# Block-diagonal attention for a pair of heads, in a kernel with two expert layers

## The chip, the core and the metric

The kernel runs on one core of a Trainium2 chip. The metric is the device time in microseconds (us). Three runs of the kernel before gave 758.82, 764.75 and 754.58 us, median 758.82. The profile is of one further execution of 762.52 us.

## The reference

Three computations in a row, all on float32 inputs and outputs. The change touches the first.

```python
# q, k, v: 4 batches x 8 heads x 768 positions x 64;  mem_k, mem_v: 8 rows per head
chunk, left_ctx, right_ctx = (32, 16, 8)
for c in range(768 // 32):
    q_c   = q[:, :, 32*c : 32*c + 32]
    k_ctx = k[:, :, max(0, 32*c - 16) : min(768, 32*c + 40)]     # v_ctx likewise
    k_full = concatenate([mem_k, k_ctx])                          # 8 + up to 56 keys
    scores = matmul(q_c, k_full.T) / 8
    a = exp(scores - max(scores));  a = a / (sum(a) + 1e-9)
    out[:, :, 32*c : 32*c + 32] = matmul(a, v_full)
x = out as [3072, 512]
# soft mixture: logits = x @ phi, softmax over tokens and over slots, 8 experts on 4 slots each
# top-2 mixture: noisy gate, each token through its two experts (512 -> 1024 -> 512), weighted sum
```

## The kernel before, in words

The program is written engine by engine. Each engine has its own ordered list of instructions, and semaphores order the engines against each other. SyncE (SP) issues the loads in the order of its list.

**Attention** runs over 16 pairs of heads, 4 per batch: the function `step(b, m)` of each engine is one pair, and the batches 1 and 2 are a hardware loop around four such steps. The number of a pair is `g`. A pair has 24 chunks of 32 queries. The two heads of a pair lie in partitions 0 to 63 and 64 to 127.

- SP: `load_qk` (L311) loads q and k two pairs ahead into one raw buffer each, `load_v` (L321) loads the windows of v into `vW` (double-buffered, keys in partitions), `load_memv` the memory values, `load_early` 1 MB of first-layer weights per step in the first three batches.
- POOL: `reorder` (L460, copy at L468) puts the two heads side by side, q and then k.
- PE: `turn_qk` (L556) transposes them. `scores` (L576) makes for each chunk and head one product: stationary operand 64 rows x 32 queries, streamed operand 64 rows x 64 keys from `kW`, where every chunk has its own copy of its 64 keys. After every second chunk `keep_clock` (L550) issues one 128x128 float16 product whose result nobody reads, the filler. `turn_a` transposes the weights, `attend` (L605) multiplies them with `vW` in the same form, fillers included. The order of a step is scores(g+1), turn q(g+2), turn a(g), turn k(g+2), attend(g).
- ACT: `copy_q`, then `copy_a`, then `exp` of the next pair, then `copy_k` (L891), which writes the memory keys (L894) and three overlapping pieces of every chunk's window (L904) into `kW`.
- DVE: `softmax` (two masks, maximum, subtraction, sum, reciprocal), `norm` (L1083), which divides and writes `x1`, and `spread_memv` (L1099), which writes the memory values and zeros over all 24 chunks of `vW` before v is loaded into it.

A float32 product is two MATMUL instructions in the trace, a float32 transpose is one.

After attention come the soft expert layer (L655 to L769), the routing, a scatter of token rows to a table sorted by expert (L522), and the last stage: 55 tiles of 128 rows, two float16 layers each (L822, L831), added to the output by indirect DMA (L531). When the last scores are done POOL issues the zeroing of the output; when the last attend is done SP begins to load the remaining weights.

## Time and profile before

| | |
|---|---|
| profiled execution | 762.52 us, span 760.8 us |
| PE busy | 642.0 us, 84% |
| DVE, ACT, POOL busy | 332.4, 228.0, 184.6 us |
| first scores start | 12.92 us |
| last scores done | 227.7 us |
| last normalisation of attention done | 242.5 us |
| DMA, mean over the span | 154 GB/s |

How to read it: PE is TensorE, PEld its loading of stationary operands, DVE VectorE, ACT ScalarE, POOL GpSimd. Durations of single matmuls overlap, so the time of a group is best taken from start to start. Granted clock (PEclk) 1.00 is TensorE's upper level of 2.4 GHz, 0.50 its lower one of 1.2 GHz. The DMA share is the mean busy share of the 16 DMA engines. The chain of waits is the chain of work that ended last, followed back.

### The profile page before, as it was taken

The page shows a single profiled execution, that of the slowest core. Times are in us where ns is not written, and L with a number is a line of the kernel's source. Part 1 is how long each engine was busy: PE and PEld are TensorE (multiplying, and loading weights), DVE is VectorE, ACT ScalarE, POOL GpSimd, SP SyncE. Part 2 cuts the span into 40 slices and gives each one's busy share as a digit, 9 for nine tenths or more (in the row PEclk, how much of TensorE's full clock was granted, in tenths as well). Part 3 has the DMA queues.
Part 4 walks back from the last instruction along what each step waited for, and adds up shares of the span by engine and source line. Part 5 has one row for each costly group of instructions (what it writes and reads, how often), then busy time and mean ns, then how long its engine had stood idle before and what let it go on. Part 6 is the DMA issues. An engine that isn't in the chain of part 4 may idle for free.

```text
span 760.8 us, 18972 instructions
## 1 busy us (share of the span) xinstructions
PE 642.0 (84%) x6916; PEld 357.9 (47%) x6917; DVE 332.4 (44%) x543; ACT 228.0 (30%) x616; POOL 184.6 (24%) x159
## 2 busy tenths in 40 slices
PE   5999999699998969766430899999989999999992
PEld 3566666366665526433100445445444545444441
DVE  2333334133434652156370465665555566531120
ACT  2422424042422220010020344443434443443341
POOL 2211101010102000004786032332332233322221
PEclk9998999599999989897655799999999999999997
DMA  7769677558539999999805836455454543343332
GB/s 154 221 163 187 173 193 182 160 139 194 93 60 308 106 317 395 397 408 409 313 10 124 175 42 152 58 137 120 79 139 62 120 78 52 44 52 41 43 48 33
DMA packets 120601, 117.51 MB, mean 154 GB/s; under 512 B 57600, under 2 KB 87088, under 8 KB 120544
## 3 DMA queue, kind: packets, MB, share of 16 engines
q1 hardware_dynamic: 109104, 93.80, 42.1%
q0 software_dynamic: 11440, 22.87, 19.8%
q8 instruction: 45, 0.74, 0.4%
q14 instruction: 12, 0.10, 0.1%
HBM read 91.79 MB, written 22.76 MB: 151 GB/s over the span
## 4 chain that ended last, share of the span: by engine, by line
PE 57%; DMA 21%; issue 10%; DVE 3%; SPq 3%; ACT 3%; POOL 0%; ACTq 0%; DVEq 0%; POOLq 0%
PE ps L831 21%; DMA out_dram<-logits,arena 9%; DMA out_dram<-comb,arena 9%; PE ps L553 9%; PE ps L587 7%; PE ps L616 7%; DMA arena<-in_moe_w_dram 3%; PE ps L572 3%; PE ps L822 2%; PE ps L655 2%; PE ps L732 1%; SPq L418 1%; SPq L433 1%; ACT arena L920 1%; PE ps L761 1%
## 5 line engine op out<-in xcount | busy, mean ns | idle before, releaser
L831 PE MATMUL ps<-arena 128*128 x1320 | 300.2, 381 | 4.3 <-issue 3.5
L831 PEld LDWEIGHTS ps<-arena 128*128 128x128 f16 x1320 | 125.8, 98 | 143.6 <-issue 11.4
L1385 DVE SCALAR_TENSOR_TENSOR arena<-ps,arena 128x1024 f16<-128x1024 f32 x55 | 67.3, 1224 | 171.4 <-ACT arena L998 171.4
L998 ACT ACTIVATE arena<-ps 128x512 f16<-128x512 f32 x110 | 59.7, 594 | 130.3 <-PE ps L822 130.3
L553 PE MATMUL ps<-ident 128*128 128x128 f16 x384 | 90.9, 237 | 0.6 <-issue 0.5
L587 PE MATMUL ps<-arena 64*32 64x64 f32 x1536 | 72.1, 248 | 11.1 <-issue 11.1
L531 POOL DMA_INDIRECT out_dram<-logits,arena x28 | 47.9, 1710 | 123.6 <-DMA out_dram<-comb,arena 75.1
L531 POOL DMA_INDIRECT out_dram<-comb,arena x27 | 47.8, 1770 | 115.5 <-DMA out_dram<-logits,arena 90.7
L616 PE MATMUL ps<-arena 64*32 64x64 f32 x1536 | 65.5, 228 | 5.2 <-ACT arena L920 5.0
L468 POOL COPY arena<-arena 128x768 f32<-128x768 f32 x32 | 26.5, 828 | 173.8 <-PE ps L572 156.1
L522 POOL DMA_INDIRECT slot_table<-arena,zeros x48 | 51.5, 1072 | 29.8 <-DVE zeros L1283 15.5
L886 ACT COPY arena<-ps 128x512 f32<-128x512 f32 (+1 forms) x32 | 14.6, 515 | 143.8 <-PE ps L572 143.8
L553 PEld LDWEIGHTS ps<-ident 128*128 128x128 f16 x384 | 37.0, 96 | 39.6 <-issue 8.8
L587 PEld LDWEIGHTS ps<-arena 64*32 64x32 f32 x1536 | 34.3, 113 | 27.4 <-issue 12.3
L793 PE MATMUL ps<-arena,soT 128*32 128x256 f32 x256 | 28.5, 479 | 19.1 <-issue 12.4
L1320 DVE TENSOR_REDUCE stat<-arena 128x1 f32<-128x2048 f32 x16 | 36.3, 2276 | 16.9 <-issue 16.9
L616 PEld LDWEIGHTS ps<-arena 64*32 64x32 f32 x1536 | 32.2, 105 | 21.5 <-issue 8.6
L1083 DVE TENSOR_TENSOR arena<-ps,stat 128x768 f32<-128x768 f32 (+1 forms) x16 | 15.3, 957 | 53.4 <-PE ps L616 53.4
L822 PEld LDWEIGHTS ps<-small,arena 128*128 x440 | 30.2, 98 | 17.3 <-issue 4.5
L822 PE MATMUL ps<-small,arena 128*128 128x128 f16 x440 | 35.6, 221 | 2.9 <-ACT small L990 2.8
L572 PE MATMUL ps<-ident,arena 128*128 128x128 f32 x192 | 34.1, 325 | 4.3 <-POOL arena L468 3.6
L1350 DVE SCALAR_TENSOR_TENSOR arena<-arena,stat 128x2048 f16<-128x2048 f32 x16 | 37.4, 2343 | 0.0
(212 smaller groups left out, 577.9 us busy)
## 6 DMA issues: line engine op xcount, KB each, us to landing
arena<-in_moe_w_dram SPq DMA_DIRECT2D x26, 2048.0 KB, 18.7
arena<-in_moe_w_dram SPq DMA_DIRECT2D x12, 1024.0 KB, 5.8
arena<-in_v_dram SPq DMA_DIRECT2D x32, 308.0 KB
out_dram<-zeros POOLq DMA_DIRECT2D x2, 3200.0 KB, 18.7
arena<-in_q_dram SPq DMA_DIRECT2D x16, 384.0 KB, 4.5
arena<-in_k_dram SPq DMA_DIRECT2D x16, 384.0 KB, 5.0
arena<-arena SPq DMA_DIRECT2D x16, 128.0 KB
slot_table<-trow POOLq DMA_DIRECT2D x1, 935.0 KB, 38.1
```

The lines of the kernel that those rows point to most:

```text
L522: pool.indirect_dma_start(out=table, out_offset=bass.IndirectOffsetOnAxis(ap=posi[:, kk, t:t + 1], axis=0), in_=crow[:, t, kk, :], in_offs ...
L531: pool.indirect_dma_start(out=out, out_offset=bass.IndirectOffsetOnAxis(ap=tab[:, i, ROW - 1:ROW].bitcast(I32), axis=0), in_=ysb[i % 2], i ...
L553: mm(ps[:, bank, 3 * P:4 * P], ident[:, :].bitcast(F16)[:, 0:P], ident[:, :].bitcast(F16)[:, 0:P], start=True, stop=True)
L572: last = nc.tensor.transpose(psT[x % 2][:, t * P:(t + 1) * P], src[:, (x % 2) * 4 + t, :], ident[:, :])
L587: last = mm(psS[j * Q:(j + 1) * Q, h, t, :], qT[i][lo:lo + 64, c * CHUNK:(c + 1) * CHUNK], kW[i][lo:lo + 64, c + 1, :], start=True, stop=True)
L616: last = mm(psO[j * Q:(j + 1) * Q, h, t, :], aT[lo:lo + 64, c * CHUNK:(c + 1) * CHUNK], vW[i][lo:lo + 64, c, :], start=True, stop=True)
L822: last = mm(psH[par][:, c // 4, (c % 4) * P:(c % 4 + 1) * P], Gs[:, bass.ds(expert, 1), c * P:(c + 1) * P].rearrange("p o n -> p (o n)"), ...
L831: last = mm(psY[par], hT[par][:, ph, c, :], W2[:, bass.ds(expert, 1), pw, c, :].rearrange("p o n -> p (o n)"), start=(c == 0 and ph == 0 a ...
L998: nc.scalar.activation(hT[par][:, 0, 4 * n:4 * n + 4, :].rearrange("p c n -> p (c n)"), psH[par][:, n, :], ACT.Relu).then_inc(relu_act, 1)
L1320: V.tensor_reduce(wmax[:, n:n + 1], raw2[k][:, n * HALF:(n + 1) * HALF], AX, ALU.max, apply_absolute_value=True).then_inc(w2_peak, 1)
L1350: last = V.scalar_tensor_tensor(out=lo, in0=raw2[k][:, n * HALF:(n + 1) * HALF], scalar=sclW, in1=hi, op0=ALU.mult, op1=ALU.subtract)
L1385: V.scalar_tensor_tensor(out=hT[i % 2][:, 1].rearrange("p c n -> p (c n)"), in0=psH[i % 2].rearrange("p a n -> p (a n)"), scalar=0.0, in1= ...
```

## The change

Both heads of a pair go into one product per chunk, with a contraction over all 128 partitions. The streamed operand holds head 0 in one half of its columns and partitions, head 1 in the other, and zeros elsewhere, so that the heads don't mix. `keep_clock` is gone with all its calls. k lies once, with padding on both sides, in `kB`, and a chunk reads its window from it; the memory keys lie in `mkB` and are multiplied six times per pair, for 128 queries at a time. q and k have one buffer each. v goes to `vB`, 128 columns per chunk. The memory values are spread by POOL in two copies, no longer by DVE. Zeros are written once at the start.

```diff
-        vW = [at(3, i * 24 * D, 24 * D).rearrange("p (c d) -> p c d", d=D) for i in range(2)]
-        qT = [at(3, 6144 + i * HP, HP) for i in range(2)]
-        kW = [at(11, i * (CH + 2) * KEYS, (CH + 2) * KEYS).rearrange("p (c k) -> p c k", k=KEYS)
-              for i in range(2)]
+        PADDED = LEFT + S + RIGHT
+        vB = [at(3, i * CH * P, CH * P).rearrange("p (c n) -> p c n", n=P) for i in range(2)]
+        mkB = at(3, 2 * CH * P + 2 * HP, 2 * P).rearrange("p (h n) -> p h n", h=2)
+        kB = at(11, 0, 2 * PADDED).rearrange("p (h n) -> p h n", h=2)
+        qT = at(11, 2 * PADDED, HP)
...
             def load_v(b, m):
-                sp.wait_ge(memv_spread, g + 1)
+                if not (isinstance(b, int) and b == 0 and m < 2):
+                    sp.wait_ge(pv_done, g - 1)
                 for h in range(2):
                     lo = h * 64
+                    own = slice(lo, lo + D)
                     for dst, src in (
-                            (vW[i][lo + NM:lo + KEYS, 1:CH - 1, :],
+                            (vB[i][lo + NM:lo + KEYS, 1:CH - 1, own],
...
             load_qk(0, 1)
+            sp.wait_ge(vb_zeroed, 1)
             load_v(0, 0)
...
             def reorder(b, m):
                     pool.wait_ge(done, (g + 1) * 16)
+                    if n == 0 and not first:
+                        pool.wait_ge(memv_spread, g if isinstance(b, int) and b == 0 and m < 3 else g - 1)
...
+            def spread_memv(b, m, after):
+                g, i = b * PPB + m, m % 2
+                if isinstance(b, int) and b == 0 and m < 2:
+                    if m == 0:
+                        pool.wait_ge(vb_zeroed, 1)
+                else:
+                    pool.wait_ge(pv_done, g - 1)
+                pool.wait_ge(memv_loaded[i], (b * (PPB // 2) + m // 2 + 1) * 32)
+                pool.wait_ge(k_ordered, after)
+                pool.sem_inc(pool_passed, 1)
+                nc.gpsimd.tensor_copy(vB[i][0:NM, :, 0:D],
+                                      mvn[i][0:NM, :].unsqueeze(1).to_broadcast([NM, CH, D])
+                                      ).then_inc(memv_half, 1)
+                pool.wait_ge(memv_half, g + 1)
+                pool.sem_inc(pool_passed, 1)
+                nc.gpsimd.tensor_copy(vB[i][64:64 + NM, :, D:2 * D],
+                                      mvn[i][64:64 + NM, :].unsqueeze(1).to_broadcast([NM, CH, D])
+                                      ).then_inc(memv_spread, 1)
...
             with pool.Fori(1, B) as b:
                 for m in range(PPB):
                     reorder(b, m)
+                    spread_memv(*((b, m - 1) if m else (b - 1, PPB - 1)), b * PPB + m + 1)
+            spread_memv(B - 1, PPB - 1, PAIRS)
...
             def scores(b, m):
+                for t in range(ST):
+                    mm(psS[:, t // 3, t % 3, :, 0:NM], qT[:, t * P:(t + 1) * P],
+                       mkB[:, :, bass.ds(g * NM, NM)], start=True, stop=True)
                 for c in range(CH):
                     t, j = c // CPT, c % CPT
-                    for h in range(2):
-                        lo = h * 64
-                        last = mm(psS[j * Q:(j + 1) * Q, h, t, :], qT[i][lo:lo + 64, c * CHUNK:(c + 1) * CHUNK],
-                                  kW[i][lo:lo + 64, c + 1, :], start=True, stop=True)
-                    if c % 2 == 0:
-                        keep_clock(2)
+                    last = mm(psS[j * Q:(j + 1) * Q, t // 3, t % 3, :, NM:KEYS],
+                              qT[:, c * CHUNK:(c + 1) * CHUNK], kB[:, :, c * CHUNK:c * CHUNK + WIN],
+                              start=True, stop=True)
...
             def attend(b, m):
+                pe.wait_ge(memv_spread, g + 1)
                 for c in range(CH):
                     t, j = c // CPT, c % CPT
-                    for h in range(2):
-                        lo = h * 64
-                        last = mm(psO[j * Q:(j + 1) * Q, h, t, :],
-                                  aT[lo:lo + 64, c * CHUNK:(c + 1) * CHUNK],
-                                  vW[i][lo:lo + 64, c, :], start=True, stop=True)
-                    if c % 2 == 0:
-                        keep_clock(6)
+                    last = mm(psO[j * Q:(j + 1) * Q, t // 3, t % 3, :, :], aT[:, c * CHUNK:(c + 1) * CHUNK],
+                              vB[i][:, c, :], start=True, stop=True)
...
             def copy_q(b, m):
-                if not (isinstance(b, int) and b == 0 and m < 2):
-                    act.wait_ge(scores_done, g - 1)
+                if not (isinstance(b, int) and b == 0 and m < 1):
+                    act.wait_ge(scores_done, g)
...
             def copy_k(b, m):
-                nc.scalar.copy(kW[i][:, 1:CH + 1, 0:NM],
-                               mkT[:, bass.ds(g * NM, NM)].unsqueeze(1).to_broadcast([P, CH, NM]))
+                if not (isinstance(b, int) and b == 0 and m < 1):
+                    act.wait_ge(scores_done, g)
                 for x in range(2):
                     act.wait_ge(qk_turned, g * 4 + (x + 3))
...
+                    first, tiles = x * 4 * P, (4, 2)[x]
+                    for h in range(2):
+                        own = slice(h * 64, h * 64 + 64)
+                        last = nc.scalar.copy(
+                            kB[own, h, LEFT + first:LEFT + first + tiles * P].rearrange(
+                                "c (u p s) -> c u s p", p=P, s=2),
+                            psT[x][own, 0:tiles * P].rearrange("c (u s p) -> c u s p", p=P, s=2))
                     last.then_inc(k_copied, 1)
...
             def norm(b, m):
-                V.tensor_tensor(
-                    x1[:, bass.ds(b * ST, ST), m * P:(m + 1) * P].rearrange("p t (h d) -> p h t d", h=2),
-                    psO, ri[i].rearrange("p (t h) -> p h t", h=2).unsqueeze(3).to_broadcast([P, 2, ST, D]),
-                    ALU.mult).then_inc(x1_ready, 1)
+                for n in range(2):
+                    last = V.tensor_tensor(
+                        x1[:, bass.ds(b * ST + n * 3, 3), m * P:(m + 1) * P].rearrange(
+                            "p t (h d) -> p t h d", h=2), psO[:, n],
+                        ri[i][:, n * 6:n * 6 + 6].rearrange("p (t h) -> p t h", h=2).unsqueeze(3).to_broadcast(
+                            [P, 3, 2, D]), ALU.mult)
+                last.then_inc(x1_ready, 1)
...
-            for i in range(2):
-                V.memset(mvn[i], 0.0).then_inc(mvn_zeroed, 1)
-            V.memset(at(11, 0, 2 * (CH + 2) * KEYS), 0.0).then_inc(kw_zeroed, 1)
-            dve.wait_ge(mvn_zeroed, 2)
-            spread_memv(0, 0)
-            spread_memv(0, 1)
+            V.memset(at(11, 0, 2 * PADDED), 0.0)
+            V.memset(mkB, 0.0).then_inc(kw_zeroed, 1)
+            V.memset(at(3, 0, 2 * CH * P), 0.0).then_inc(vb_zeroed, 1)
```

## Rows read from the trace of the kernel before

**Rows 1.** The page's first part: busy time, share, instructions.

```profile
PE 642.0 (84%) x6916; PEld 357.9 (47%) x6917; DVE 332.4 (44%) x543; ACT 228.0 (30%) x616; POOL 184.6 (24%) x159
```

**Rows 2.** The chain of waits up to 245 us, by line.

```profile
by line: PE ps L553 26.5%; PE ps L587 22.5%; PE ps L616 21.1%; PE ps L572 8.5%; issue 8.3%; ACT arena L920 4.0%; ACT arena L886 2.2%; PE ps L601 2.2%; DMA arena<-in_k_dram 1.7%; PE ps L655 1.0%; SPq L307 0.5%; DVE arena L1083 0.4%; POOL are
```

**Rows 3.** Stretches: us, busy (x) of PE, PEld, DVE, ACT, POOL, PEclk, DMA share, GB/s.

```profile
0.00:180.00 180.00, 157.56 (x2604) 102.56 (x2605) 63.26 (x106) 54.63 (x183) 27.34 (x45) 0.91 0.71 174
177.10:189.72 12.62, 12.27 (x236) 8.09 (x236) 5.25 (x9) 4.41 (x15) 1.66 (x2) 1.00 0.87 202
189.72:202.34 12.62, 12.27 (x235) 8.08 (x236) 5.25 (x9) 4.43 (x15) 1.66 (x2) 1.00 0.60 119
202.34:215.01 12.67, 12.38 (x235) 8.08 (x236) 5.25 (x9) 4.38 (x15) 1.66 (x2) 1.00 0.38 60
```

**Rows 4.** Stretches, after attention, same columns.

```profile
280.00:300.00 20.00, 17.71 (x340) 11.79 (x344) 5.48 (x15) 3.16 (x6) 0.00 (x0) 1.00 1.04 399
```

**Rows 5.** Timeline of PE in attention: start us, us, engine line op.

```profile
...
192.50 0.23 PE L553 MATMUL ps<-ident 128*128 128x128 f16 x1
...
192.66 0.32 PE L616 MATMUL ps<-arena 64*32 64x64 f32 x8
...
192.90 0.23 PE L553 MATMUL ps<-ident 128*128 128x128 f16 x1
```

**Rows 6.** Timeline of PE in the first expert stage.

```profile
327.21 1.96 PE L761 MATMUL ps<-arena,small 128*32 128x128 f32 x64 [0.23 <-DVE small L1200]
...
330.17 0.43 PE L769 MATMUL ps<-wgn,soT 128*32 128x16 f32 x8 [0.27 <-DVE soT L1191]
```

**Rows 7.** Stretches: two scores blocks, same columns as Rows 3.

```profile
12.92:20.39 7.47, 7.47 (x109) 3.89 (x110) 0.00 (x0) 0.00 (x0) 1.27 (x4) 1.00 1.03 163
40.61:45.80 5.19, 5.19 (x114) 3.20 (x114) 1.82 (x2) 0.00 (x0) 0.00 (x0) 1.00 0.31 68
```

**Rows 8.** Timeline of all engines after a scores block ended.

```profile
189.65 0.64 PEld L572 LDWEIGHTS ps<-ident,arena 128*128 128x128 f32 x6
...
190.34 0.93 ACT L886 COPY arena<-ps 128x512 f32<-128x512 f32 x2 [8.08 <-PE ps L572]
...
191.14 0.96 DVE L1070 TENSOR_TENSOR logits<-ps,stat 128x768 f32<-128x768 f32 x1
...
192.13 0.84 ACT L912 ACTIVATE logits<-logits 128x768 f32<-128x768 f32 x1
...
192.88 0.33 ACT L894 COPY arena<-mkT 128x192 f32 x1
...
193.12 1.77 ACT L904 COPY arena<-ps 128x256 f32<-128x256 f32 x9
```

**Rows 9.** The chain of waits, in order of time: start us, us.

```profile
66.99 1.11 issue
...
74.15 1.47 PE ps L572 x6
...
76.90 1.28 PE ps L572 x6
...
135.64 5.91 issue
```

**Rows 10.** Timeline of the first 24 us, all engines.

```profile
1.25 0.28 POOL L456 TENSOR_SCALAR_AFFINE_SELECT ident<-ident 128x128 f32<-128x128 f32 x1 [0.24 <-POOL ident L454]
1.73 2.83 DVE L1103 MEMSET arena<- 128x3328 f32 x1 [0.64 <-issue]
...
7.04 0.83 POOL L468 COPY arena<-arena 128x768 f32<-128x768 f32 x1 [0.41 <-DMA arena<-in_k_dram]
...
8.71 9.65 SPq L338 DMA_DIRECT2D arena<-in_v_dram  x12
```

**Rows 11.** Timeline at the end of the last scores.

```profile
227.76 0.09 DVE L1064 MEMSET ps<- 32x32 f32 x1 [3.03 <-PE ps L587]
```

**Rows 12.** A stretch after the gap at 66.99 us, columns of Rows 3.

```profile
70.00:72.00 2.00, 2.00 (x36) 1.03 (x35) 0.00 (x0) 0.00 (x0) 0.00 (x0) 0.50 0.96 192
```

More of the change, by code:

```diff
@@ L342, in load_memv @@
                 i = m % 2
-                if isinstance(b, int) and b == 0 and m < 2:
-                    sp.wait_ge(mvn_zeroed, 2)
-                else:
+                if not (isinstance(b, int) and b == 0 and m < 2):
                     sp.wait_ge(memv_spread, g - 1)
@@ L488, in _ @@
             reorder(0, 3)
+            spread_memv(0, 2, PPB)
             pool.dma_start(phi_sb[:, :, :], phi.rearrange("(c p) s -> p c s", p=P)).then_inc(small_loaded, 16)
@@ L636, in _ @@
             turn_qk(0, 0, (0, 1, 2, 3))
+            pe.wait_ge(mkT_ready, 2)
             scores(0, 0)
@@ L885, in copy_q @@
                     tiles = (4, 2)[x]
-                    nc.scalar.copy(qT[i][:, x * 4 * P:(x * 4 + tiles) * P]
+                    nc.scalar.copy(qT[:, x * 4 * P:(x * 4 + tiles) * P]
                                    .rearrange("c (u p s) -> c u s p", p=P, s=2),
@@ L891, in copy_k @@
             def copy_k(b, m):
-                g, i = b * PPB + m, m % 2
-                nc.scalar.copy(kW[i][:, 1:CH + 1, 0:NM],
-                               mkT[:, bass.ds(g * NM, NM)].unsqueeze(1).to_broadcast([P, CH, NM]))
+                g = b * PPB + m
+                if not (isinstance(b, int) and b == 0 and m < 1):
+                    act.wait_ge(scores_done, g)
                 for x in range(2):
                     act.wait_ge(qk_turned, g * 4 + (x + 3))
-                    for u in range(2 - x):
-                        rows = psT[x][:, u * 2 * P:(u + 1) * 2 * P].rearrange("p (s c n) -> p s c n", s=2, c=8)
-                        c0 = (x * 2 + u) * 8
-                        for first, lo, hi, to in ((c0 + 1, 0, CHUNK, LEFT), (c0, 0, RIGHT, LEFT + CHUNK),
-                                                  (c0 + 2, CHUNK - LEFT, CHUNK, 0)):
-                            last = nc.scalar.copy(
-                                kW[i][:, first:first + 8, NM + to:NM + to + hi - lo].rearrange(
-                                    "p c (n s) -> p s c n", s=2), rows[:, :, :, lo // 2:hi // 2])
+                    first, tiles = x * 4 * P, (4, 2)[x]
+                    for h in range(2):
+                        own = slice(h * 64, h * 64 + 64)
+                        last = nc.scalar.copy(
+                            kB[own, h, LEFT + first:LEFT + first + tiles * P].rearrange(
+                                "c (u p s) -> c u s p", p=P, s=2),
+                            psT[x][own, 0:tiles * P].rearrange("c (u s p) -> c u s p", p=P, s=2))
                     last.then_inc(k_copied, 1)
@@ L1091, in step @@
                 norm(b, m)
-                if not (last and m >= PPB - 2):
-                    spread_memv(*((b, m + 2) if m + 2 < PPB else (b + 1, m + 2 - PPB)))
-            def spread_memv(b, m):
-                g, i = b * PPB + m, m % 2
-                dve.wait_ge(memv_loaded[i], (b * (PPB // 2) + m // 2 + 1) * 32)
-                V.tensor_copy(vW[i], mvn[i].unsqueeze(1).to_broadcast([P, CH, D])).then_inc(memv_spread, 1)
-            for i in range(2):
-                V.memset(mvn[i], 0.0).then_inc(mvn_zeroed, 1)
-            V.memset(at(11, 0, 2 * (CH + 2) * KEYS), 0.0).then_inc(kw_zeroed, 1)
-            dve.wait_ge(mvn_zeroed, 2)
-            spread_memv(0, 0)
-            spread_memv(0, 1)
+            V.memset(at(11, 0, 2 * PADDED), 0.0)
+            V.memset(mkB, 0.0).then_inc(kw_zeroed, 1)
+            V.memset(at(3, 0, 2 * CH * P), 0.0).then_inc(vb_zeroed, 1)
             softmax(0, 0)
```

41 lines of the change are left out of this document (21 added, 20 removed).

## The prediction

> **What bounds the kernel now.** I read the page's first two parts, then the chain of waits up to 245 us, then one pair step of attention instruction by instruction, then the stretches by engine. The page shows TensorE (PE) busy 84% of the span; the other engines stay under half [rows 1]. The reader should see that this average mixes two regimes. From 12.92 us to about 242 us the kernel does attention, 16 pairs of heads one after the other, and the chain of that stretch is mostly PE: the filler matmuls (L553) have 26.5%, the scores (L587) 22.5%, weights times V (L616) 21.1% [rows 2]. In a pair step at full clock PE is busy 12.3 of 12.6 us, VectorE (DVE) 5.3, ScalarE (ACT) 4.4, GpSimd (POOL) 1.7 [rows 3]. So in this stage a shorter PE saves time until something else ends last. The DMA share is what to look at next: 0.87 in a step that loads q, k, v and 1 MB of early weights, 0.60 in one that loads q, k and v, 0.38 in one that loads v alone [rows 3]. In engine-time these are 0.87 x 12.62 = 11.0 us, 7.6 us and 4.8 us. A step that needs 11.0 us of the DMA engines can't be much shorter than that.
>
> The stage after attention is full of weight loads, at a DMA share of 1.04 and 399 GB/s in its middle [rows 4]. Its loads start when the last scores and the last weights-times-V are done, so it moves with the end of attention and doesn't hide the gain. The last stage (L831) is not touched.
>
> **The change, part by part.**
>
> *Weights times V.* Now 96 matmul instructions (48 products, two instructions each in float32) and 12 fillers. They come in periods of 8 + 1: 192.50 to 192.90 is 0.41 us, of which the 8 take the last 0.24, or 30 ns each [rows 5]. Twelve periods are 4.9 us. After: 48 instructions of 128 rows x 32 columns over 128 streamed elements, no filler. The kernel already has this very form, L761: 64 of them take 1.96 us from 327.21 on, so 31 ns each, with the last one's tail included [rows 6]. 48 x 31 = 1.5 us. Saved: 3.4 us per step.
>
> *Scores.* Also 4.9 to 5.2 us now (5.19 from 40.61 to 45.80) [rows 7]. After: 48 instructions over 112 elements, 1.4 us by the same row, and 12 for the memory keys (six products, 128-column stationary operand, 16 streamed). No row has that form. The low end is L769, 16 streamed elements with a 32-column operand, 0.43/8 = 54 ns [rows 6]; the high end is the load of a full float32 operand of 128 columns, 0.64/6 = 107 ns in the transposes [rows 8]. I take 107, because that load is what they share: 1.3 us. Scores become 2.7 us. Saved: 2.4 us.
>
> PE work per step falls from 12.3 to 12.3 - 3.4 - 2.4 = 6.5 us at full clock. PE stops being the limit.
>
> *What is late next, by compute.* q and k are now single-buffered, so the loop runs: scores(g+1) end, mask, maximum, subtraction on DVE, exp on ACT, copy of k(g+2) on ACT, scores(g+2). In the trace scores end at 189.65, the subtraction ends at 192.10, exp at 192.97 [rows 8]. The k copy was 0.33 + 1.77 us; it becomes four copies, two of 512 and two of 256 elements, and such a pair takes 0.93 us [rows 8], so 1.9 us: k is ready 5.2 us after the scores end. With 2.7 us of scores the loop is 7.9 us at the 2.4 GHz level. Single buffering costs nothing here, since the q and k copies already run after the scores that free the buffer; without that order they would wait one scores block, 2.7 us.
>
> At the 1.2 GHz level: the first scores block takes 7.47 us instead of 5.19 (the clock column says 1.00 in both, so that the first one is at the low level is my reading of its duration) [rows 7], and six transposes 1.47 us instead of some 0.7 [rows 9]. The new form is bounded by twice its full-clock time, 5.4 us. Turning q, a and k takes 4.0 us (74.15 to 78.18) [rows 9]; the k copy starts after the first four of the last six, 3.7 us after the scores end, and takes 1.9: k ready at 5.6. The loop is then 11.0 us.
>
> *DVE* loses the spreading of memory values and the normalisation splits in two, about +0.15 us; it's off the chain either way. *POOL* takes the spreading: two copies of 1536 elements in a row on 8 partitions. L468 moves 768 elements in 0.83 us [rows 10], so 1.66 us each; the dearest POOL row per element is the select at the start, 0.28 us for 128 elements, which would give 3.4 us each [rows 10]. I take 1.66 (same operation). POOL has then 1.7 + 3.3 = 5.0 us a step, 8.4 at the high end. The new waits: spreading waits for weights-times-V of two pairs back, and behind it on POOL stand the next reorders of q and k, hence SyncE's next q and k loads; weights-times-V waits for the spreading, and behind it on PE stand the next scores. With 5.0 us of 11 there is room; with 8.4 there is still room at 11, none at 7.9.
>
> *SyncE (SP)* issues the same transfers. The v load waited for DVE's spreading; it now waits for weights-times-V of two pairs back, which ends about 2 us earlier. Behind it stand the memory values, the early weights and the next q and k. Six of its DMAs take 4.8 us to issue where the queue is full (9.65 for twelve) [rows 10], which leaves 6 us of a step for the five others: no limit.
>
> *Start.* DVE clears 1584 + 256 + 6144 elements; by the 3328 elements in 2.83 us [rows 10] that is 1.6 us before ACT may copy the memory keys and 5.2 us more before v is loaded, done at about 7.8 us, while v was issued at 8.71 [rows 10]. No cost; if q came sooner it would show, up to 1 us.
>
> **The sum, on the profiled execution** (762.52 us, of which 760.8 span; it lies 3.7 us above the median 758.82). Scores(0) start at 12.92; at the low clock they now take up to 5.4 us: end 18.3 instead of 20.4. Then 15 loops to the end of scores(15), 227.7 in the trace [rows 11], so 13.8 us each now. They are more than 12.6 because PE has bare gaps of 1.11 us at 66.99 and 5.91 us at 135.64 in which it waits for nothing that the profile shows, I take it for its supply of instructions [rows 9]; after the first the granted clock is 0.50 [rows 12]. Twelve loops carry early weights: 12 x 11.0 (DMA) = 132. Three don't: between 7.6 (DMA), 7.9 (full clock) and 11.0 (low clock) I take 8.5: 25.5. For the gaps I keep half of those seen (PE issues about half as many instructions), 4 us. 18.3 + 132 + 25.5 + 4 = 179.8, against 227.7: 48 us less. The tail from there to the last normalisation (15 us now) shrinks by some 6 us, which I count as nothing since the zeroing of the output keeps the DMA engines busy from the last scores on; it's a bound. 762.5 - 48 = 714.5, on the median **711 us**.
>
> [...] PE gets 4.5 us of gaps in an 11 us step and loses its fillers. In the trace a gap of 1.11 us in a stretch with fillers was followed by the 0.50 clock [rows 9, 12]. [...]
>
> **The rivals.**
> (a) *DMA overlaps better.* Over the first 180 us the share is 0.71, 128 us for 12 weight-carrying steps and the first q and k: 10.2 us a step if the 5.6 us of two pairs' first q and k (7.6 - 4.8 = 2.8 each) are taken off [rows 3]. With 10.2 and 7.9: 18 + 122 + 24 = 164, 64 less: 695 us, or 689 with all of the tail. For it: the 11.0 may hold waiting inside packets. Against: the queue can't be full all the time.
> (b) *Low clock throughout, and instruction gaps as now.* Compute and DMA both need 11.0 and no longer cover each other; half way to the 12.6 of now is 12. 12 x 12 + 3 x 11 + 18 + 9 = 204: 24 less, 735 us. [...] Against: the new products stream over all four column groups without a break.
> (c) *Nothing gained, the pairing cancels out.* [...] If the four column groups took turns, each instruction would cost a quarter-array stream by itself, four times 31 = 124 ns, 96 of them 11.9 us a step: loop over 12.6, time 755 to 765. L761 speaks against it [rows 6].
> (d) *POOL becomes the bound: slower.* Place: the two spreading copies, in front of the reorders. Price: step = 1.7 + 2x. It decides from x = 5.5 us (12.6 a step) and costs time over the present average from x = 6.1. At x = 7, 15.7 a step over 15 loops is 235 + 18 = 253, 26 more: 785 us. For it: no row shows a copy on 8 partitions on POOL. Against: the high end in the trace is 3.4.
>
> **Chances.** Forecast 0.50, (a) 0.22, (b) 0.19, (c) 0.05, (d) 0.04. The range takes in (a) with its tail and (b): 682 to 740. Within 2% of the median is 744 to 774, about what a measurement can tell from no change. Faster by more 0.91, same 0.05, slower 0.04.
>
> **What would show it.** Right: both products at 31 to 35 ns an instruction at full clock; DMA share above 0.9 from 30 to 150 us; PE busy 55 to 75% there; last scores end near 180 us; v or q loads as what weights-times-V or the turning waits for. Wrong: PE idle before scores released by ACT's k copy in the early loops (compute, not DMA, is the bound); POOL busy over 0.8; a later stage that starts earlier but ends at the old time.

## The result and the profile after

The changed kernel takes 706.56 us (median of four runs, 701.28 to 708.73), the kernel before 758.01 us in the same session. The ratio is 0.930, 95% interval 0.921 to 0.939. The profiled execution took 704.59 us, span 702.7, against 762.52 and 760.8: 58.1 us less of span. The prediction was 711 us. Run again later beside other kernels, it gave 710.0 us and a ratio of 0.932 (0.925 to 0.940). Medians below are of all four executions of a kernel; the ratios leave out executions that came out clearly slower than the others of the same kernel (1404 us among 685 to 692 without v loads, 755 among 738 to 740 in the kernel before without fillers, and single ones of 716 and 736 us in two more).

The page's first part, against [rows 1], and the chain of waits up to 200 us, against [rows 2]:

```profile
PE 545.9 (78%) x5188; PEld 326.4 (46%) x5189; DVE 323.7 (46%) x543; ACT 227.7 (32%) x521; POOL 229.6 (33%) x191
```

```profile
by line: SPq L343 40.4%; issue 9.5%; SPq L320 6.1%; PE ps L678 5.4%; PE ps L598 4.3%; SPq L351 3.9%; PE ps L610 3.8%; PE ps L614 3.7%; PE ps L689 3.2%; SPq L360 2.4%; PE ps L641 2.3%; DMA arena<-in_v_dram 2.2%; DMA arena<-in_k_dram 2.1%; PE
```

PE does 96 us less. What the chain names has changed: in [rows 2] it was three lines of PE with 70%, here it is SP issuing the loads of v (L343), 40.4%. The six issues for one pair take up to 8.9 us there (8.86 from 40.81 us on). I read it as SP standing in its list until the DMA queues take the next transfer, not as SP being slow: in the run below that has the early weights out of the way the same six take 4.6 to 6.4 us (from 41 to 137 us). The stretch from 36 to 140 us says the same (us, busy (x) of PE, PEld, DVE, ACT, POOL, PEclk, DMA share, GB/s), and beside it the list of waits from 35 to 170 us (in total, times, longest):

```profile
36.00:140.00 104.00, 79.21 (x1287) 69.32 (x1276) 46.24 (x92) 43.88 (x90) 44.86 (x42) 0.85 1.00 221
```

```profile
PE ps L641 <- DMA arena<-in_v_dram: 20.8, 9, 5.1
...
PE ps L610 <- issue: 6.8, 7, 1.3
```

The DMA share is 1.00, PE is busy 76% of the stretch at a mean granted clock of 0.85, and weights-times-V (L641) waits 20.8 us in all for its v, nine times. One such wait, with the blocks of PE around it (timeline: start, us), and one loop at full clock near the end of attention:

```profile
79.12 2.79 PE L641 MATMUL ps<-arena 128*32 128x128 f32 x48 [5.08 <-DMA arena<-in_v_dram]
```

```profile
163.68 1.52 PE ps L641 x48
...
165.86 1.48 PE ps L610 x12
167.34 1.33 PE ps L614 x48
```

The first of these (2.79 us for the 48 instructions) came after 5.08 us of waiting and ran at the lower clock (granted 0.50); the others are at full clock: 1.52 us for weights-times-V, 1.48 + 1.33 us for the scores. These answer to [rows 5] and [rows 7]. How far the two levels lie apart, the last stage of this trace shows with float16 instructions of 512 streamed columns (L854, in the kernel before L831): eight in a row start 0.42 us apart at a granted 0.50 (the first at 546.90 us, the eighth at 549.86), sixteen 0.216 us apart at 1.00 (from 550.17 us to the next group's start at 553.62). That is 1.2 and 2.4 columns per ns. The 1.2 and 2.4 GHz by which the prediction calls the levels are an estimate from these two rates, one column a cycle assumed.

The waits for v are one half of the picture. The first of them comes at 79 us; the six loops before it take 8.1 to 9.3 us each, and there PE waits for something else. ACT's copy of k and PE's next scores:

```profile
66.23 2.08 ACT L926 COPY arena<-ps 64x512 f32<-64x512 f32 x4
68.57 1.51 PE L610 MATMUL ps<-arena 128*128 x12 [1.25 <-issue]
```

The copy ends at 68.31 and the scores start 0.26 us later. In each of these six loops, and in three of the nine behind, the scores start 0.10 to 0.26 us after the last k copy ended, so the "issue" before L610 is this wait. Compute sets the pace of these loops while the DMA engines are busy all the same (share 0.95 from 18.37 to 71.37 us) and fall behind; then v is late, and the loops that wait for it take up to 13.6 us.

Where the time came from, by five marks that both traces have:

| | before | after | difference |
|---|---|---|---|
| first scores done (VectorE's first instruction behind them) | 20.5 | 18.5 | 2.0 |
| last scores done [rows 11] | 227.8 | 168.7 | 59.0 |
| zeroing of the output issued | 228.0 | 171.9 | 56.1 |
| first scatter to the token table | 350.2 | 288.6 | 61.6 |
| end of the span | 760.8 | 702.7 | 58.1 |

All of the gain is made in attention. The stage behind it is full of weight loads as before (the row answers to [rows 4]) and moved as a whole:

```profile
220.00:240.00 20.00, 18.51 (x401) 12.43 (x405) 5.16 (x17) 0.00 (x0) 0.00 (x0) 1.00 1.04 398
```

The 15 loops between the ends of two scores blocks took 13.8 us each before and take 10.0 now: 10.1 in the twelve that carry early weights, 9.6 in the other three.

### The profile page after: what moved, and what is told of

Same layout as the page of the kernel before. It is cut to its first block, busy times and chain, and to the rows that moved or that the text cites. A ratio compares the mean times of both kernels' runs of the same rounds, so it can differ in the third digit from the quotient of the medians.

```text
span 702.7 us, 15538 instructions
## 1 busy us (share of the span) xinstructions
PE 545.9 (78%) x5188; PEld 326.4 (46%) x5189; DVE 323.7 (46%) x543; ACT 227.7 (32%) x521; POOL 229.6 (33%) x191
## 4 chain that ended last, share of the span: by engine, by line
PE 34%; DMA 29%; SPq 15%; POOL 8%; issue 7%; DVE 4%; ACT 2%; ACTq 0%; POOLq 0%; DVEq 0%
PE ps L854 19%; DMA out_dram<-logits,arena 13%; SPq L343 11%; DMA out_dram<-comb,arena 11%; POOL slot_table L554 7%; DMA arena<-in_moe_w_dram 3%; PE ps L845 2%; PE ps L755 2%; SPq L320 2%; PE ps L784 2%; PE ps L678 2%; PE ps L598 1%; SPq L351 1%; PE ps L610 1%; PE ps L614 1%
## 5 line engine op out<-in xcount | busy, mean ns | idle before, releaser
L854 PE MATMUL ps<-arena 128*128 x1320 | 301.9, 383 | 5.4 <-issue 4.7
L854 PEld LDWEIGHTS ps<-arena 128*128 128x128 f16 x1320 | 126.0, 98 | 146.1 <-issue 14.1
L641 PE MATMUL ps<-arena 128*32 128x128 f32 x768 | 28.5, 304 | 24.3 <-DMA arena<-in_v_dram 20.8
L488 POOL COPY arena<-small 8x1536 f32<-8x1536 f32 x16 | 23.3, 1458 | 50.0 <-DMA small<-in_mem_v_dram 47.6
L845 PEld LDWEIGHTS ps<-small,arena 128*128 x440 | 30.7, 98 | 18.4 <-issue 5.6
L1029 ACT ACTIVATE small<-arena,stat 128x1 f32 (+1 forms) x55 | 16.2, 295 | 67.9 <-PE ps L854 36.8
L641 PEld LDWEIGHTS ps<-arena 128*32 128x32 f32 x768 | 23.9, 122 | 27.8 <-issue 27.8
L610 PE MATMUL ps<-arena 128*128 128x16 f32 (+1 forms) x192 | 27.3, 281 | 11.6 <-issue 9.7
L610 PEld LDWEIGHTS ps<-arena 128*128 128x128 f32 x192 | 25.9, 214 | 16.1 <-issue 16.1
L926 ACT COPY arena<-ps 64x512 f32<-64x512 f32 (+1 forms) x64 | 32.2, 503 | 3.4 <-PE ps L598 2.6
L840 PE MATMUL ps<-ident,small 128*128 128x128 f16 x55 | 12.2, 222 | 26.2 <-ACT small L1006 25.8
L816 PE MATMUL ps<-arena,soT 128*32 128x256 f32 x256 | 19.9, 467 | 13.1 <-DMA arena<-in_moe_w_dram 13.1
```

What stands on the lines that cost most here:

```text
L610: mm(psS[:, t // 3, t % 3, :, 0:NM], qT[:, t * P:(t + 1) * P], mkB[:, :, bass.ds(g * NM, NM)], start=True, stop=True)
L641: last = mm(psO[j * Q:(j + 1) * Q, t // 3, t % 3, :, :], aT[:, c * CHUNK:(c + 1) * CHUNK], vB[i][:, c, :], start=True, stop=True)
L845: last = mm(psH[par][:, c // 4, (c % 4) * P:(c % 4 + 1) * P], Gs[:, bass.ds(expert, 1), c * P:(c + 1) * P].rearrange("p o n -> p (o n)"), ...
L854: last = mm(psY[par], hT[par][:, ph, c, :], W2[:, bass.ds(expert, 1), pw, c, :].rearrange("p o n -> p (o n)"), start=(c == 0 and ph == 0 a ...
L926: last = nc.scalar.copy(kB[own, h, LEFT + first:LEFT + first + tiles * P].rearrange("c (u p s) -> c u s p", p=P, s=2), psT[x][own, 0:tiles ...
```

## The experiments

Two theories stood against each other. **D**: the DMA engines set the pace of attention now. **C**: the chain of compute (scores, softmax, exp, k copy) and the lower clock set it. And one question was open behind both: which of the two parts of the change made PE short, the fillers left out or the two heads in one product.

### v not loaded

```diff
-                if not (isinstance(b, int) and b == 0 and m < 2):
-                    load_v(b, m)
...
-                pe.wait_ge(v_loaded[i], (b * (PPB // 2) + m // 2 + 1) * 96)
+                pe.wait_ge(v_loaded[i], 96)
```

> The changed kernel, but v is loaded for the first two pairs only and the other 14 pairs multiply with what lies in the buffer (the loads of v are left out, so the output is another one). It takes 4.8 us of DMA engine time out of a loop and leaves every compute instruction in. Theory D (the DMA engines set the pace of attention, 10.0 us a loop over 15 loops): the loops fall to what ACT, DVE and PE need, 7.9 to 8.5 us at full clock, the last scores end at about 18.4 + 15 x 8.2 = 141 us instead of 168.7, and the time falls by about 25 us to some 680 us; PE hardly waits for a DMA before weights-times-V. Rival C (the chain scores, softmax, exp, k copy and a low clock set the pace): the last scores stay at 160 to 169 us and the time within 8 us of 706.

Measured: 691.8 us, ratio 0.903 (0.894 to 0.912). Last scores at 151.9 us, loops of 8.9 us. The stretch in attention:

```profile
36.00:126.00 90.00, 75.37 (x1276) 67.48 (x1268) 45.11 (x90) 44.62 (x90) 47.64 (x43) 0.87 0.64 203
```

At a DMA share of 0.64 PE waits for no DMA, and the loop stands at 8.9 us: this is the compute loop, at a mean clock of 0.87. In every loop the scores start within 0.5 us of the end of the k copy. C in its pure form is out, since the last scores moved by 17 us. D is right for the average of a loop, but the room it leaves is small: I expected 8.2 us a loop and 141 us for the last scores. Taking away almost half of a loop's DMA work gives 1.1 us a loop, since compute ends right behind.

### Early weights loaded after attention

```diff
             def step(b, m, last=False):
...
-                if not last:
-                    load_early(b, m)
...
             sp.wait_ge(scores_done, PAIRS)
+            for eb in range(B - 1):
+                for em in range(PPB):
+                    load_early(eb, em)
```

> The changed kernel, but the 12 MB of weights that attention loads on the side are loaded right after it, before the others. Same bytes, same packets. Theory D: the 12 loops lose 3.4 us of DMA time each, so the last scores end 15 to 25 us earlier than 168.7, but the weights-bound stage behind gets 12 MB more, 30 us at 400 GB/s, so the time is the same or up to 15 us longer than 706. Rival C: the last scores don't move, and the time is about 30 us longer, 736.

Measured: 724.1 us, ratio 0.949 (0.943 to 0.954). Last scores at 153.5 us, 15 us earlier; first scatter at 307.1 us, 18 us later than in the changed kernel. The time is 18 us longer, a little more than the 15 that D allowed and well under the 30 of C.

```profile
36.00:127.00 91.00, 75.45 (x1275) 67.29 (x1265) 44.94 (x90) 44.53 (x90) 48.02 (x43) 0.88 0.89 165
```

The loops are 9.1 us at a share of 0.89. The weights hold attention up by 1 us a loop and cost more where they were put: the stage after attention had no room. The loop ends at the same 9 us as without the v loads, although other transfers were taken out: again the compute loop.

### Fillers put back

`keep_clock` is defined again as in the kernel before, and called after every second chunk.

```diff
+                    if c % 2 == 0:
+                        keep_clock(2)
                 last.then_inc(scores_done, 1)
...
+                    if c % 2 == 0:
+                        keep_clock(6)
                 last.then_inc(pv_done, 1)
```

> The changed kernel with the 24 fillers per pair put back (one 128x128 float16 product after every second chunk). Theory D: PE has room (6.5 of 10 us), the 24 x 0.16 = 3.8 us disappear in it in the loops that wait for v, so the time is at most 15 us longer, 706 to 721. Theory that the clock matters: the fillers hold the granted clock at 1.00 between 40 and 130 us, where it was 0.76 to 0.91, and the time falls by up to 10 us. Rival C: every loop pays 3.8 us, 15 x 3.8 = 57 us, 763.

Measured: 832.3 us, ratio 1.091 (1.083 to 1.099). That is 69 us above the dearest case on record; I had priced a filler with what it takes in the old timeline. The loops are 16.3 to 19.9 us, PE is busy 99% of the stretch, and even so the mean granted clock is 0.88:

```profile
36.00:250.00 214.00, 211.63 (x1763) 120.68 (x1762) 52.34 (x106) 53.23 (x108) 54.35 (x49) 0.88 0.51 130
```

PE's timeline shows a period of 0.50 us for one filler (L585) and four instructions of the new form (L649):

```profile
106.40 0.23 PE L585 MATMUL ps<-ident 128*128 128x128 f16 x1
106.56 0.41 PE L649 MATMUL ps<-arena 128*32 128x128 f32 x4
106.90 0.23 PE L585 MATMUL ps<-ident 128*128 128x128 f16 x1
```

Without fillers the four take 4 x 1.52/48 = 0.13 us. So a filler between products on tiles of 32 columns costs 0.37 us, as much as twelve of the instructions beside it. (From the start to the end of a whole block it is (6.42 - 1.52)/12 = 0.41 us.) Of this, 0.16 us lie between the filler's start and the next row's, 0.21 in the rows behind it. What makes a filler between such products that dear isn't shown: no run has one on a tile of the products' own shape.

### The kernel before without its fillers

```diff
                                   kW[i][lo:lo + 64, c + 1, :], start=True, stop=True)
-                    if c % 2 == 0:
-                        keep_clock(2)
...
-                    if c % 2 == 0:
-                        keep_clock(6)
```

> The kernel before with its fillers taken out and nothing else. It parts the change in two. If the fillers cost what they take in the timeline (24 x 0.16 = 3.8 us of a 12.6 us step), the step at full clock is 8.8 us, DMA holds it at 10 to 11, and most of the 51 us come from this alone: some 715. If the small products can't hold the clock without them, the step is the one at the low clock (two blocks of 7.5 - 12 x 0.2 = 5.1 us, and 4.0 us of transposes, 14.2 us), 780 us, and the pairing is what makes it possible to leave them out.

Measured: 739.4 us, ratio 0.968 (0.960 to 0.975). A block of weights-times-V in its old form, without fillers:

```profile
168.02 1.17 PE L614 MATMUL ps<-arena 64*32 64x64 f32 x96
```

96 instructions in 1.17 us, 12 ns each. In the kernel before they took 4.9 us with 12 fillers among them [rows 5]: 0.31 us a filler (0.33 from start to end of a whole block, which took 5.13 us). **The old products were never slow; the fillers made them so.** The pair in one product takes 1.52 us, more than the two apart. In the scores the pairing costs more: an undisturbed block of the old form takes 1.16 us without fillers, the new one 2.8, of which 1.48 are the memory keys.

The loops were 11.0 us on average. Behind them the run lost 26 us again: PE finished the last scores at 180.0 us (the expectation of the next run says 180.8, where VectorE, still busy with a spreading, took them up), and the first scatter came at 328.0, 148 us apart against 122 in the kernel before. The chain and the stretch show why:

```profile
182.58 7.22 SPq L338
189.85 30.40 DMA arena<-in_v_dram
220.38 1.62 PE ps L614 x89
```

```profile
200.00:220.00 20.00, 0.00 (x0) 0.00 (x0) 0.00 (x0) 0.00 (x0) 0.00 (x0) 0.50 0.83 96
```

The last issue of v, at 182.58 us, came just behind the zeroing of the output, which was issued at 180.32, when the last scores were done. The load landed at 220.25 us, and all engines stood still for it. A faster PE started the zeroing before the last v was issued. In the changed kernel v doesn't wait for the spreading of memory values: its last issue was at 168.97 us, the zeroing at 171.85, and the last weights-times-V had no wait for v.

### Fillers out, and the zeroing after the last weights-times-V

```diff
-            pool.wait_ge(scores_done, PAIRS)
+            pool.wait_ge(pv_done, PAIRS)
```

> The kernel before without fillers, and GpSimd's zeroing of the output waits for the last weights-times-V instead of the last scores. Without fillers alone the run took 739 us, its last scores ended at 180.8 us, and its last load of v landed at 220 us, behind the zeroing. If that collision is what kept the time so far above the changed kernel, the last attention ends near 190 us instead of 223, and the time falls to about 715 us; what is left to 706 is the slower loops (11.0 us against 10.0), in which PE stands still inside a block of scores for 1 to 8 us waiting for nothing that the profile shows, with its 192 instructions a pair against 108. If the zeroing has nothing to do with it, 739.

Measured: 714.3 us, ratio 0.938 (0.935 to 0.942). The time is 25 us shorter, the ratio 0.030, or 23 us. The collision accounts for 23 us: from the last scores to the first scatter it's now 125 us instead of 148; the rest was gained in the loops before. What is left to the changed kernel is 0.938 against 0.930 to 0.932, intervals that overlap: **two small edits of the kernel before give nearly all of what the change gives.** Its loops are slower, 10.7 us against 10.0, in spite of PE's lighter work. PE stops inside blocks of scores:

```profile
101.29 1.34 PE L614 MATMUL ps<-arena 64*32 64x64 f32 x96
110.66 0.45 PE L587 MATMUL ps<-arena 64*32 64x64 f32 x13 [8.04 <-issue]
113.72 1.49 PE L587 MATMUL ps<-arena 64*32 64x64 f32 x83 [2.60 <-issue]
```

13 instructions of a block ran, then 2.60 us of nothing, then the other 83; before the block PE stood for 8.04 us, of which 1.6 can be the wait for the k copy, which ended at 104.25. No semaphore lies within a block. The places repeat. The scores of pairs 5 to 8 belong to the first pass of the hardware loop, those of pairs 9 to 12 to the second, and in both passes PE stops behind instruction 13, 53, 95 and 8 of the block, pair by pair. The run without fillers alone has the same eight places. The longest stop stands before pair 9, the first block of the second pass, and so it does in the kernel before (5.91 us at 135.64 [rows 9]), which has only 8.1 us of such stops in its scores from 36 to 150 us. Taking out the fillers made PE run into more of them.

### The same with the early weights late

The edit is that of the second experiment, on the last one's kernel.

> The kernel before without fillers and with the zeroing after the last weights-times-V (714 us), and in addition the 12 MB of early weights loaded after attention. It tests what the stops of PE inside blocks of scores are (8.0 and 2.6 us between 102 and 114 us in that run, 40 us of them in all from 35 to 170 us). If they are PE's supply of instructions, fetched by DMA behind a full queue of data, they shrink with the load: the loops fall from 11.0 us to 8.0 to 9.0, the stops to under 15 us. If they are something else in this instruction list (its length alone, or the array), they stay at about 40 us and the loops at 10 to 11 us. The time itself is 720 to 745 us either way, since the weights have to be loaded later.

Measured: 728.4 us, ratio 0.955 (0.944 to 0.965). The loops fell from 11.1 to 9.7 us in the first twelve, the share to 0.71, but PE's idle time in and before scores blocks that nothing in the profile ends stayed at 31 us (35 us in the kernel above, both from 36 to 150 us; some of the gaps before blocks can be waits for the k copy). The stops are at the same places of the list:

```profile
97.90 0.46 PE L588 MATMUL ps<-arena 64*32 64x64 f32 x13 [5.81 <-issue]
102.60 1.49 PE L588 MATMUL ps<-arena 64*32 64x64 f32 x83 [4.24 <-issue]
```

Again 13, a stop, 83. So the place is the instruction list's, and the load sets the length only in part (8.04 to 5.81 us for this one, and the 2.60 became 4.24). Inside the blocks of pairs 5 to 12 the eight stops sum to 18.9 us instead of 23.3: those of the even pairs shrank to under 1 us, those of the odd ones grew. I had expected less than 15 us if they go with the load and about 40 if not; it is neither. The changed kernel has no stop inside a scores block at all, with 60 instructions in it instead of 96. Its queue of instructions moved 0.41 MB, against 0.67 MB in this kernel and the one above and 0.74 MB in the kernel before (page, third part; the changed kernel first, then the one above):

```profile
q8 instruction: 25, 0.41, 0.3%
```

```profile
q8 instruction: 41, 0.67, 0.5%
```

That the stops are PE's instruction supply is thus my reading and not shown: the kernel before moved the most and stopped the least of the four with the old products, which fits a slower PE that the supply keeps up with, but no run tests that.

### Spreading on DVE

```diff
         def _(pool):
-            def spread_memv(b, m, after):
...
         def _(dve):
...
                 norm(b, m)
+                if not (last and m >= PPB - 2):
+                    spread_memv(*((b, m + 2) if m + 2 < PPB else (b + 1, m + 2 - PPB)))
...
+            def spread_memv(b, m):
...
+                dve.wait_ge(memv_loaded[i], (b * (PPB // 2) + m // 2 + 1) * 32)
+                V.tensor_copy(vB[i][0:NM, :, 0:D], mvn[i][0:NM, :].unsqueeze(1).to_broadcast([NM, CH, D]))
+                V.tensor_copy(vB[i][64:64 + NM, :, D:2 * D],
+                              mvn[i][64:64 + NM, :].unsqueeze(1).to_broadcast([NM, CH, D])
+                              ).then_inc(memv_spread, 1)
```

> The changed kernel with the spreading of the memory values given back to VectorE (two copies of 8 partitions, about 1 us each or less, after each normalisation). It tests the rival in which GpSimd's two copies hold up the reorders and so the loads of q and k. If GpSimd costs nothing (my prediction), the time is that of the changed kernel, within 1%, or a few us longer where VectorE's two copies come before the next maximum. If GpSimd holds up the loads, the last scores come 5 to 15 us earlier.

Measured: 707.0 us, ratio 0.928 (0.922 to 0.933), against 0.930 and 0.932 for the changed kernel. Where the spreading is done makes no difference that these intervals can show, some 1%. The profiled execution was the one of 716 us, so its trace isn't read here.

### q and k in rows of six

```diff
-                    sp.dma_start(dst.rearrange("p h (u s) d -> p h u (s d)", s=2),
-                                 src[bass.ds(g * 2, 2)].rearrange("h (u p s) d -> p h u (s d)", p=P, s=2)
+                    sp.dma_start(dst.rearrange("p h s d -> p h (s d)"),
+                                 src[bass.ds(g * 2, 2)].rearrange("h (p s) d -> p h (s d)", s=ST)
...
-                    nc.scalar.copy(qT[:, x * 4 * P:(x * 4 + tiles) * P]
-                                   .rearrange("c (u p s) -> c u s p", p=P, s=2),
-                                   psT[x][:, 0:tiles * P].rearrange("c (u s p) -> c u s p", p=P, s=2)
+                    nc.scalar.copy(qT.rearrange("c (p s) -> c s p", s=ST)[:, x * 4:x * 4 + tiles, :],
+                                   psT[x][:, 0:tiles * P].rearrange("c (s p) -> c s p", p=P)
```

(and the k copy in the same way)

> The changed kernel, but q and k are loaded with six rows in a row per partition (packets of 1536 bytes instead of 512), and ACT puts the columns back in order when it copies the transposes (step of 6 elements instead of 2). If the DMA engines set the pace of attention (share 1.00 from 36 to 140 us) and q and k cost 2.8 us of a loop at 281 GB/s, the same bytes at 400 GB/s cost 2.0: 0.8 us less for each of 15 loops, 12 us, and with the loop of 8.7 to 8.9 us that compute allows at most (10.0 - 8.8) x 15 = 18 us. Expected: last scores at about 157 us, time 694 to 700 us in the measure of the 706. If compute, instruction supply or the clock set the pace, nothing moves. If the stride slows ACT's copies (0.9 to 1.2 us a pair more), the time rises by up to 15 us.

Measured: 729.6 us, ratio 0.954 (0.946 to 0.961): slower than the changed kernel. The DMA part came true: the loads of q land after 3.4 us (5.8 in the changed kernel), the share falls to 0.88. The copies became the bound: in every loop the scores start 0.1 to 0.5 us after the last k copy. The four k copies on ACT in this kernel, and then in the changed one:

```profile
83.83 3.42 ACT L925 COPY arena<-ps 64x512 f32<-64x512 f32 x4
```

```profile
66.23 2.08 ACT L926 COPY arena<-ps 64x512 f32<-64x512 f32 x4
```

Writing with a step of 24 bytes instead of 8 costs ACT 1.3 us for 4 copies of 1536 elements together. The loops were 11.9 us, at a compute loop that had been 8.9: 3.0 us more, and the k copies are only 1.3 of them. The lower clock is another part: the granted clock is 0.78 from 36 to 140 us, and a scores block takes 4.4 us on average against 3.2 without v loads. The rest, with two q copies that take 1.57 us instead of 0.93, I haven't split. That is C by hand, and it shows how near C lies behind D.

### The k copy shared between ACT and DVE

ACT copies head 0. `copy_k2` on DVE is the same code for head 1, called in `softmax` behind the subtraction, for the pair whose k has just been turned. PE waits for both.

```diff
-                    for h in range(2):
+                    for h in range(1):
                         own = slice(h * 64, h * 64 + 64)
                         last = nc.scalar.copy(
...
                                     [P, 2, ST, KEYS]), ALU.subtract).then_inc(shifted, 1)
+                if after:
+                    copy_k2(*after)
...
                 pe.wait_ge(k_copied, g * 2 + 2)
+                pe.wait_ge(k_copied2, g * 2 + 2)
```

> The changed kernel, with the k copy shared: ACT copies head 0, DVE head 1, between its subtraction and its sum. It shortens what compute needs, not what the DMA engines need. The k copy is 2.0 us at the end of ACT's part of the loop; shared it is 1.0, so a loop that compute limits falls from 8.8 to 7.9 us. If the DMA engines set the pace (share 1.00, 10.0 us a loop), the last scores move by no more than 5 us from 168.7 and the time stays within 1% of the changed kernel. If compute sets it, 15 x 0.9 = 13 us less, 693.

> The changed kernel as it is, on the chip of the next two, for a direct comparison: ratio to the kernel before 0.93, some 706 us.

Measured: 705.5 us, ratio 0.924 (0.916 to 0.933); the changed kernel on the same chip 710.0 us, 0.932 (0.925 to 0.940). The intervals overlap. Four loops fell to 6.9 to 7.3 us, three others took 14.4 to 14.7, and the average stayed at 10.3 in both: PE finished the last scores at 169.6 us against 173.2, and 3.1 us of this are the first block of scores (done at 15.3 instead of 18.4). A shorter compute loop only lets PE wait longer for v: D again, for the average.

### Both

The edits of the last two kernels together.

> Both limits at once: q and k in rows of six (1536 byte packets, some 0.8 us of DMA time less a loop) and the k copy shared between ACT and DVE. With rows of six alone the two k copies of 512 and 256 elements took 3.4 us on ACT (2.0 before) and the loops 11.4 to 12.5 us. Shared, ACT needs 1.7 us for its half; if DVE's strided write is no dearer than ACT's, compute needs 0.1 + 2.3 + 0.9 + 1.7 + 2.8 = 7.8, with slack 8.6 us, and DMA 9.2 us: last scores at about 18.5 + 15 x 9.3 = 158 us, time 694 to 698. If DVE's write with a step of 6 is slow (over 3 us for 768 elements), 706 or more.

Measured: 699.4 us, ratio 0.917 (0.910 to 0.924), the fastest kernel of the study that loads all of v, 1.5% under the changed kernel on the same chip. Last scores in the profiled execution at 165.8 us, 7.5 earlier than the changed kernel beside it, 8 later than expected. The loops are 9.8 us, 0.5 less than with the copy shared alone (0.8 had been expected of the larger packets). Eleven of them take 7.9 to 9.4 us, but four with waits for v, each with a scores block at the lower clock (5.14 us), take 12.6 to 14.7.

```profile
107.85 1.54 DVE L1087 COPY arena<-ps 64x512 f32<-64x512 f32 x2 [0.16 <-PE ps L600]
...
108.90 1.57 ACT L928 COPY arena<-ps 64x512 f32<-64x512 f32 x2
```

DVE's half with the step of 24 bytes costs what ACT's does (1.54 and 1.57 us); with the step of 8 bytes, in the kernel above, DVE's took 1.04 us.

## Why the prediction was right, and where it was right for the wrong reason

- *PE's new blocks.* Forecast 1.5 us for weights-times-V and 2.7 for the scores; 1.52 and 2.81 at full clock. First scores at the lower clock (read from the duration; the clock row says 1.00 there too): 2.71 + 2.40 = 5.1, bound 5.4. Reading L761 [rows 6] for a form that the kernel already had was what carried the forecast. The 107 ns for a memory-key instruction was low: 1.48/12 = 123.
- *What saved PE's time.* I wrote that the change "saves 3.4 us per step" in one block and 2.4 in the other, and counted the old instructions at 30 ns each from the row between two fillers [rows 5]. That was wrong in its cause. Of the 0.24 us between two fillers 0.14 were the price of the filler, not eight instructions at 30 ns; without fillers they take 12 ns. In weights-times-V, leaving out the fillers saves 3.7 us a block, and the pairing gives 0.35 us of that back; in the scores it gives back 1.6 us. The sizes of the new blocks were forecast rightly; what saved PE's time was that the fillers are gone, and the pairing cost PE some 2 us a loop. Rival (c) had 124 ns for an instruction of the new form, and it takes 32; but two row tiles for a contraction of 64 take 1.17 us a block and one product over 128 rows 1.52, so the pairing by itself gains PE nothing. L761 gave the price of the new form rightly and said nothing about what the old one could do. Why a filler costs 0.31 us between the old products and 0.37 between the new, no run isolates.
- *DMA as the next bound.* Right for the average: share 1.00, waits for v, loads of v in the chain, and four experiments (no v loads and no early weights make the loops shorter, a shorter compute loop alone doesn't, with larger packets it does). Not right for each loop, as the sum has it: one of the prediction's own signs of being wrong, PE idle before the scores until ACT's k copy is done in the early loops, did come, in the first six. The term was too large: 12 x 11.0 = 132 us, measured 121.4, 10.1 a loop. The step of 11.0 came from one stretch of 12.62 us at 0.87 [rows 3]; the 180 us average gave 10.2, and I put that in rival (a). The average was the better row.
- *The three last loops.* 8.5 forecast, 9.6 measured; weights-times-V waited for v in each, 3.1, 3.5 and 0.7 us. *Gaps:* 4 us forecast on top, none inside blocks. Together: last scores at 168.7 us and not near 180, which the prediction gave as a sign of being right. PE's 76% lies just over the 55 to 75% given there.
- *Tail.* Counted as nothing. From the zeroing to the first scatter it's 116.8 us against 122.2, so 5.4 us of the bound of 6 did arrive. The zeroing itself started 3.1 us after the last scores instead of 0.2, behind GpSimd's last spreading; from the first scatter to the end 3.5 us were lost (414.1 against 410.6 us; the profiled runs of this study lie between 409.7 and 418.1 there). 59.0 - 2.9 + 5.4 - 3.5 = 58 us, and 48 were forecast. The time of 706.6 us lies between the forecast's 711 and the 695 of rival (a), whose 10.2 us a loop is what was measured; (a)'s short loops of 7.9 us were 9.6. That the forecast of 711 is within 5 us is in part luck. In the profiled executions it is off by 10 us (48 against 58); in the medians 48 us were forecast and 51 measured, since the profiled execution lies above the median before (762.5 against 758.8) and under it after (704.6 against 706.6).
- *Compute loop.* Forecast 7.9 at full clock, 11.0 at the low one; measured without v loads 8.9 at a mean clock of 0.87, which lies between.
- *GpSimd.* 1.66 us a copy forecast, 1.46 measured, no cost within 1% (spreading on DVE 0.928 against 0.930). Rival (d) is out.
- *Clock.* The lower level came (0.85 on average from 36 to 140 us), but not throughout, as (b) has it, and not with each wait of PE: the block behind a wait of 5.08 us took 2.79 us instead of 1.52, those behind waits of 3.10 and 3.52 us took 1.52 us, at full clock. The three short loops, which at the low clock were forecast at 11.0 us, took 9.6 at a mean clock of 1.00. Fillers would not have been the answer: with them, and PE busy 99% of the stretch, the clock was 0.88 and the loops 18 us.

## What to carry to other kernels

Price a filler by taking it out, not by its row: here 0.21 of its 0.37 us stood in the rows of its neighbours. When one engine is made shorter, look for the transfers that its end sets off (the zeroing here, 23 us) before crediting the time. An average over loops can hide two limits: look at which wait ends last in each. And read a DMA bound from the longest stretch that has the same loads, not from the busiest one (10.2 us a loop from 180 us, 11.0 from 12.62; measured 10.1).

## What the hardware showed that I had not expected

- A 128x128 float16 product between float32 products on 64x32 tiles costs 0.31 us, between those on 128x32 tiles 0.37 us, at full clock (0.33 and 0.41 by whole blocks).
- 96 float32 matmul instructions on eight 64x32 tiles, streaming 64 elements each, run in 1.17 us, 12 ns each; 48 on four 128x32 tiles, streaming 128, in 1.52 us, 32 ns each. By output the old form is the faster.
- ACT and DVE both pay for writing float32 with a step of 24 bytes: a k copy of 1536 elements 3.4 us instead of 2.1 with a step of 8 bytes on ACT, half of it 1.54 instead of 1.04 on DVE.
- PE stops for 0.5 to 5 us at fixed places of a long instruction list, inside blocks without a wait, at the same places in both passes of the hardware loop and in three kernels, and for up to 8 us before the second pass. Less load on the DMA engines shortened some of these stops and lengthened others. Blocks of 60 instructions instead of 96 had none.
